# Routed experts on tiles of 256 tokens, with the up projection computed transposed

## What was changed

An expert tile is 256 tokens in place of 128. In the up projection w1 is stationary (128 by 128) and the transposed tokens are moving (256 columns), so the hidden values come out transposed. They come in eight chunks of 128 hidden units: 12 matmuls of 256 columns each, into one of four PSUM banks, and each chunk has semaphores of its own. ScalarE and VectorE split a chunk straight into hidt_h and hidt_l; the transposes of the hidden rows are gone. The down projection takes a chunk for both halves of the tile (6 matmuls of 512 columns), into two banks. TensorE's order is: three chunks down of tile t, then in turn a chunk up of t+1 and a chunk down of t, the input transposes of t+2 after chunk 5. x_in, xt_h and xt_l hold one tile of 256 tokens; y_sb now lies where the dense stage keeps xs, so that stage waits for the last store.

The diff cut to its core (left out: the routing steps in a new order, the choice of the first expert by the largest count, the shapes of the table, the padding rows):

```diff
-CAP = TOKENS + P
-CAPT = CAP // P
-SLOTS = TILES + EXPERTS
-SURE = TILES
+ET = 2 * P
+CAP = TOKENS + ET
+CAPT = CAP // ET
+SURE = TOKENS // ET
+SLOTS = SURE + EXPERTS
...
-        x_in = at("x_in", 57, [P, 2, ROW])
-        xt_h = at("xt_h", 135, [P, KD, P], F32R)
-        xt_l = at("xt_l", 137, [P, KD, P], F32R)
-        hid = at("hid", 42, [P, FF])
-        hidt_h = at("hidt_h", 139, [P, KF, P], F32R)
-        hidt_l = at("hidt_l", 46, [P, KF, P], F32R)
-        y_sb = at("y_sb", 50, [P, 2, DIM])
+        x_in = at("x_in", 58, [P, 2, ROW])
+        xt_h = at("xt_h", 135, [P, KD, ET], F32R)
+        xt_l = at("xt_l", 139, [P, KD, ET], F32R)
+        hidt_h = at("hidt_h", 42, [P, KF, ET], F32R)
+        hidt_l = at("hidt_l", 50, [P, KF, ET], F32R)
+        y_sb = at("y_sb", 128, [P, 2, DIM])
...
-        PX, PH, PT, PY = bank[0], bank[1:3], bank[3:5], bank[5]
+        PX, PU, PY = bank[0:2], bank[2:5] + [bank[6]], (bank[5], bank[7])
...
-            def tile(t, u, i, more):
+                sp.dma_start(x_in[:], x_sorted_v[tile]).then_inc(x_in_loaded, 16)
+
+            def tile(t, u, more, no_more):
                 def load(t2):
-                    sp.wait_ge(ex_transposed, t + 1)
-                    sp.wait_ge(meta_ready, t + 1)
-                    load_x(t2, u)
+                    sp.wait_ge(ex_transposed[1], t2)
+                    sp.wait_ge(meta_ready, t2)
+                    load_x(t2)
...
+            def tile(t, u, more, no_more):
+                for h in range(2):
+                    pool.wait_ge(y_ready[h], t + 1)
+                    pool.sem_inc(y_begun, 1)
+                    pool.indirect_dma_start(y_rows, bass.IndirectOffsetOnAxis(ap=meta[:, u, h, 0:1].bitcast(I32), axis=0),
+                                            y_sb[:, h, :], None).then_inc(y_stored, 16)
...
             def x_t_high(t):
-                act.wait_ge(ex_transposed, t + 1)
-                act.activation(xt_h[:].rearrange("p k i -> p (k i)"), PX[:], ACT.Copy).then_inc(ext_h, 1)
-
-            def hidden(t):
-                act.wait_ge(hid_done[0], t + 1)
-                act.activation(hid[:, 0:512], PH[0][:], ACT.Relu).then_inc(hid_ready[0], 1)
-
-            def hidden_t_high(t):
-                for j in range(2):
-                    act.wait_ge(hid_transposed[j], t + 1)
-                    act.activation(hidt_h[:, 4 * j:4 * j + 4, :].rearrange("p k i -> p (k i)"), PT[j][:], ACT.Copy)\
-                       .then_inc(hidt_h_ready[j], 1)
+                for h in range(2):
+                    act.wait_ge(ex_transposed[h], t + 1)
+                    if h == 0 and not (isinstance(t, int) and t == 0):
+                        act.wait_ge(up_done[KF - 1], t)
+                    act.activation(xt_h[:, 2 * h:2 * h + 2, :].rearrange("p k i -> p (k i)"), PX[h][:], ACT.Copy).then_inc(ext_h[h], 1)
+
+            def hidden_high(t, chunks):
+                for c in chunks:
+                    act.wait_ge(up_done[c], t + 1)
+                    if not (isinstance(t, int) and t == 0):
+                        act.wait_ge(down_done_e[c], t)
+                    act.activation(hidt_h[:, c, :], PU[c % 4][:, 0:ET], ACT.Relu).then_inc(hid_h_ready[c], 1)
...
+            def tile(t, u, more, no_more):
                 nxt = next_expert(t)
-                hidden(t)
-                swap(nxt, w1_raw, w1_loaded, w1_h, w1_h_ready, hid_done[1], t + 1)
-
-            def tile(t, u, i, more):
-                nxt = next_expert(t)
-                hidden_t_high(t)
-                more(1, next_hidden)
-                more(2, x_t_high)
+
+                def first_part(t1):
+                    x_t_high(t1)
+                    swap(nxt, w1_raw, w1_loaded, w1_h, piece1, w1_h_ready, up_done[KF - 1], t + 1)
+                    hidden_high(t1, range(5))
+
+                more(1, first_part)
+                swap(nxt, w2_raw, w2_loaded, w2_h, piece2, w2_h_ready, down_done_e[KF - 1], t + 1)
+                more(1, lambda t1: hidden_high(t1, range(5, KF)))
...
             def x_t_low(t):
+                for h in range(2):
+                    dve.wait_ge(ext_h[h], t + 1)
+                    half = slice(2 * h, 2 * h + 2)
+                    dve.tensor_tensor(xt_l[:, half, :].rearrange("p k i -> p (k i)"), PX[h][:],
+                                      xt_h[:, half, :].rearrange("p k i -> p (k i)"), ALU.subtract).then_inc(ext_l[h], 1)
+
+            def hidden_low(t, chunks):
+                for c in chunks:
+                    dve.wait_ge(hid_h_ready[c], t + 1)
+                    dve.scalar_tensor_tensor(out=hidt_l[:, c, :], in0=PU[c % 4][:, 0:ET], scalar=0.0, in1=hidt_h[:, c, :],
+                                             op0=ALU.max, op1=ALU.subtract).then_inc(hid_l_ready[c], 1)
...
             def copy_y(t, u):
...
+                    dve.wait_ge(y_stored, 32 * t)
+                for h in range(2):
+                    dve.tensor_scalar(y_sb[:, h, :], PY[h][:], meta[:, u, h, 1:2], None, ALU.mult).then_inc(y_ready[h], 1)
...
+                def first_part(t1):
+                    x_t_low(t1)
+                    swap(nxt, w1_raw, w1_h, w1_l, piece1, w1_h_ready, w1_l_ready)
+                    hidden_low(t1, range(2))
+                    copy_meta(t1, 1 - u)
+                    find_low(t1)
+                    hidden_low(t1, range(2, 5))
+
+                more(1, first_part)
+                copy_y(t, u)
+                swap(nxt, w2_raw, w2_h, w2_l, piece2, w2_h_ready, w2_l_ready)
+                more(1, lambda t1: hidden_low(t1, range(5, KF)))
...
             first_sum(0)
+            dve.wait_ge(y_stored, 32 * count)
...
-            def transpose_in(t, u, i):
-                pe.wait_ge(x_in_loaded[u], 16 * (i + 1))
-                if isinstance(t, int) and t == 0:
-
-                    pe.wait_ge(x_ready, TILES)
-                    for m in range(KD):
-                        ins = nc.tensor.transpose(PX_FIRST[m // 2][:, m % 2 * P:(m % 2 + 1) * P],
-                                                  x_in[:, u, m * P:(m + 1) * P], ident[:])
-                        if m % 2 == 1:
-                            ins.then_inc(first_x_half, 1)
-                    pe.sem_inc(ex_transposed, 1)
-                    return
-                pe.wait_ge(ext_l, t)
+            def transpose_in(t):
+                pe.wait_ge(x_in_loaded, 16 * (t + 1))
+                for half in range(2):
+                    if not (isinstance(t, int) and t == 0):
+                        pe.wait_ge(ext_l[half], t)
+                    for k in range(2):
+                        for h in range(2):
+                            ins = nc.tensor.transpose(PX[half][:, k * ET + h * P:k * ET + (h + 1) * P],
+                                                      x_in[:, h, (2 * half + k) * P:(2 * half + k + 1) * P], ident[:])
+                    ins.then_inc(ex_transposed[half], 1)
+
+            def up(t, c, seen):
+
+                if c >= 4:
+                    pe.wait_ge(hid_l_ready[c - 4], t + 1)
+                elif not (isinstance(t, int) and t == 0):
+                    pe.wait_ge(hid_l_ready[c + 4], t)
+                to = PU[c % 4][:, 0:ET]
+                rows = slice(c * P, (c + 1) * P)
+                if c % 2 == 0:
+                    pe.wait_ge(w1_h_ready, PIECES * seen + c // 2 + 1)
+                    pe.wait_ge(w1_l_ready, PIECES * seen + c // 2 + 1)
                 for m in range(KD):
-                    ins = nc.tensor.transpose(PX[:, m * P:(m + 1) * P], x_in[:, u, m * P:(m + 1) * P], ident[:])
-                ins.then_inc(ex_transposed, 1)
-
-            def expert_up(t):
-
+                    if c == 0 and m % 2 == 0:
+                        pe.wait_ge(ext_h[m // 2], t + 1)
+                        pe.wait_ge(ext_l[m // 2], t + 1)
+                    mm(to, w1_h[:, m, rows], xt_h[:, m, :], start=(m == 0), stop=False)
+                    mm(to, w1_h[:, m, rows], xt_l[:, m, :], start=False, stop=False)
+                    ins = mm(to, w1_l[:, m, rows], xt_h[:, m, :], start=False, stop=(m == KD - 1))
+                ins.then_inc(up_done[c], 1)
+
+            def down_e(t, c, seen):
+                if c == 0 and not (isinstance(t, int) and t == 0):
+                    for h in range(2):
+                        pe.wait_ge(y_ready[h], t)
+                pe.wait_ge(hid_h_ready[c], t + 1)
+                pe.wait_ge(hid_l_ready[c], t + 1)
+                if c % 2 == 0:
+                    pe.wait_ge(w2_h_ready, PIECES * seen + c // 2 + 1)
+                    pe.wait_ge(w2_l_ready, PIECES * seen + c // 2 + 1)
+                for h in range(2):
+                    rows = slice(h * P, (h + 1) * P)
+                    mm(PY[h][:], hidt_h[:, c, rows], w2_h[:, c, :], start=(c == 0), stop=False)
+                    mm(PY[h][:], hidt_h[:, c, rows], w2_l[:, c, :], start=False, stop=False)
+                    ins = mm(PY[h][:], hidt_l[:, c, rows], w2_h[:, c, :], start=False, stop=(c == KF - 1))
```

(176 more changed lines are left out.)

163 lines of the change are left out of this document (75 added, 88 removed).

## What the kernel has to compute

```python
def _moe_ref(x, modality_id, w_gate, modality_bias, w1, w2):
    # x: (4608, 512), w1: (8, 512, 1024), w2: (8, 1024, 512)
    logits = x @ w_gate + modality_bias[modality_id]
    e_idx = np.argmax(logits, axis=1)
    ...
    for e in range(E):
        mask = e_idx == e
        if not mask.any():
            continue
        h = np.maximum(x[mask] @ w1[e], 0.0)
        out[mask] = gate_w[mask, None] * (h @ w2[e])

def _moe2_ref(x, w_in, w_out):
    h = np.maximum(x @ w_in, 0.0)
    return h * h @ w_out
```

## Baseline

| | |
|---|---|
| Time, three runs | 1457.7 us median (1456.52 to 1458.84) |
| Time of the profiled execution, and its span | 1457.22 us, 1455.6 us |
| TensorE busy in the span | 1432.0 us (98%) |
| VectorE, ScalarE busy in the span | 833.3 us (57%), 535.5 us (37%) |
| Share of TensorE in the chain that ended last | 97% |
| Loads of the input of an expert tile (x_in) | 37 |
| Loads of expert weights (w1 or w2) | 4 |
| TensorE busy in the window 300 to 425.3 us (expert stage) | 125.30 of 125.3 us |
| TensorE busy from 425.3 to 440 us (weights of the second expert) | 14.70 of 14.70 us |
| Idle before the transposes of the hidden rows of tile 0, and after them | 1.34 us, 0.33 us |
| First matmul of the expert stage | starts at 208.40 us |
| Longest wait of TensorE at the start of the dense stage | 3.0 us, for a VectorE pass over xs |
| ScalarE pass over 128x512 out of PSUM into a high part (xt_h, hidt_h) | 594 to 598 ns |
| VectorE pass over 128x512 into a low part (xt_l) | 691 ns |
| VectorE pass that scales 128x512 of the result (y_sb) | 750 ns |

### One profiled run, no edit

One profiled execution on the slowest core, in us unless ns is written; L12 is line 12 of the kernel. 1 busy time (PEld: TensorE's weight loads), 2 busy tenths in 40 slices (PEclk: granted clock), 3 DMA queues, 4 the chain that ended last, 5 costly groups with the idle time before them and its releaser, 6 DMA issues.

```text
span 1455.6 us, 29001 instructions
## 1 busy us (share of the span) xinstructions
PE 1432.0 (98%) x10177; PEld 1249.2 (86%) x10178; DVE 833.3 (57%) x1902; ACT 535.5 (37%) x1077; POOL 121.0 (8%) x139
## 2 busy tenths in 40 slices
PE   8999989999999999998999999999999999999999
PEld 7888867888888888887889999999999999999997
DVE  5768775622225333334886575756657576575754
ACT  4445543311113111113454343433434343443433
POOL 4433321100000000000000000000000000000000
PEclk9999999999999999999999999999999999999999
DMA  8999826411111111114223131221313213131211
GB/s 197 235 251 234 205 105 218 160 44 44 44 44 44 44 44 44 44 35 128 87 58 109 52 109 50 67 88 45 115 46 99 59 52 109 44 109 51 76 56 59
DMA packets 169793, 134.66 MB, mean 93 GB/s; under 512 B 119149, under 2 KB 127505, under 8 KB 169681
## 3 DMA queue, kind: packets, MB, share of 16 engines
q1 hardware_dynamic: 160848, 105.33, 26.3%
q0 software_dynamic: 7952, 27.68, 5.0%
q10 hardware_dynamic: 880, 0.14, 0.1%
HBM read 102.26 MB, written 30.85 MB: 91 GB/s over the span
## 4 chain that ended last, share of the span: by engine, by line
PE 97%; DVE 1%; issue 1%; SPq 1%; ACT 0%; DMA 0%; ACTq 0%; DVEq 0%
PE bank L1433 89%; PE bank L1648 2%; PE bank L1457 1%; PE bank L1449 1%; PE bank L1479 1%; PE bank L1616 1%; PE bank L1690 1%; SPq L397 0%; DVE xs L1348 0%; PE bank L1440 0%; SPq L401 0%; DMA x_in<-x_sorted 0%; DMA x_sorted<-pad_rows 0%; PE bank L1779 0%; DVE onehot L975 0%
## 5 line engine op out<-in xcount | busy, mean ns | idle before, releaser
L1433 PEld LDWEIGHTS bank<-xs,w_up 128*128 128x128 f32 x3024 | 381.5, 192 | 15.9 <-ACT xs L846 2.3
L1433 PE MATMUL bank<-xs,w_up 128*128 128x256 f32 x3024 | 388.0, 284 | 3.9 <-DVE xs L1348 3.0
L1433 PE MATMUL bank<-wout_h,sq_h 128*128 128x512 f32 x576 | 226.5, 393 | 0.0
L1433 PE MATMUL bank<-wout_l,sq_h 128*128 128x512 f32 x576 | 225.9, 392 | 0.0
L1433 PE MATMUL bank<-wout_h,sq_l 128*128 128x512 f32 x576 | 224.4, 390 | 0.0
L1319 DVE TENSOR_TENSOR sq_l<-sq,sq_h 128x512 fp32r<-128x512 f32 x144 | 99.5, 691 | 128.3 <-ACT sq_h L829 127.1
L829 ACT ACTIVATE sq_h<-sq 128x512 fp32r<-128x512 f32 x144 | 91.1, 632 | 139.7 <-DVE sq L1331 137.4
L1263 DVE TENSOR_TENSOR wout_l<-wout_raw,wout_h 128x512 fp32r<-128x512 f32 x144 | 99.3, 690 | 71.8 <-ACT wout_h L797 71.3
L1433 PEld LDWEIGHTS bank<-wout_h,sq_l 128*128 128x128 f32 x576 | 108.3, 188 | 23.4
L1433 PEld LDWEIGHTS bank<-wout_h,sq_h 128*128 128x128 f32 x576 | 108.7, 189 | 18.4
L1433 PEld LDWEIGHTS bank<-wout_l,sq_h 128*128 128x128 f32 x576 | 108.7, 189 | 17.2
(11 more groups left out here) (218 smaller groups left out, 1972.8 us busy)
## 6 DMA issues: line engine op xcount, KB each, us to landing
wout_raw<-in_moe_w_out SPq DMA_DIRECT2D x144, 256.0 KB, 2.6
x_in<-x_sorted SPq DMA_DIRECT2D x37, 260.0 KB, 2.7
y_in<-y_rows SPq DMA_DIRECT2D x36, 256.0 KB, 4.1
out<-y_in SPq DMA_DIRECT2D x36, 256.0 KB, 2.2
qkv<-in_k SPq DMA_DIRECT2D x32, 256.0 KB, 4.1
qkv<-in_q SPq DMA_DIRECT2D x32, 256.0 KB
qkv<-in_v SPq DMA_DIRECT2D x32, 256.0 KB
w_raw<-in_moe_w POOLq DMA_DIRECT2D x4, 2048.0 KB, 11.8
```

Source lines behind the costliest of these rows:

```text
L1433: return nc.tensor.matmul(*args, skip_group_check=True, **kw)
```

## A guess before measuring

TensorE's work per token was taken to bound the expert stage: 9 us less for tiles, 1.5 to 2 us more at the edges, about 11 us in all. Forecast 1446.5 us, 8 times in 10 between 1441 and 1455.

## Timing with the edit

About level: a run takes 0.4% more time than it did.

| | before | after |
|---|---|---|
| Time, median of 5 runs | 1457.52 us (1456.52 to 1458.84) | 1463.1 us (1461.9 to 1464.05) |
| Ratio after/before, 95% interval | | 1.004 (1.0029 to 1.005) |
| Span of the profiled execution | 1455.6 us | 1461.6 us |
| First matmul of the expert stage starts | 208.40 us | 209.89 us |
| Scaling of the last tile's result (y_sb) starts | 671.90 us | 668.08 us |

The change made the kernel slower by 0.4%. The table splits the 6.0 us that the span grew by: 1.5 us more up to the first expert matmul, 5.3 us less in the expert stage (463.5 to 458.2 us), 9.8 us more from there to the end, where the diff changed no product.

The account below looks back on a forecast made before the run.

Parts of the forecast that it names:

- the edge to the dense stage: Ahead of the dense stage: the wait for the last store may cost 1 us.
- A premise: Expert stage: 37 tiles for 36 tiles' worth of tokens and two experts mean 19 tiles of 256.
- the work of a tile: TensorE, expert stage: a tile of 256 takes 23.4 us, 1.1 us less than two old tiles (24.5 us).
- The narrower matmuls: Up projection: matmuls of 256 columns take back 0.45 us of the 1.58 us that the removed transposes give.
- 9 us for the tiles: Expert stage: 37 x 12.26 = 453.6 us becomes 19 x 23.4 = 444.6 us.
- about 3.5 us for waits that go: Expert stage edges: the 1.95 us wait at the last tile and about 1.6 us behind the first up projection mostly go.
- the hand-overs stay hidden: Behind the last up chunk: ScalarE's about 1.5 us and VectorE's 0.7 us more hide behind three down chunks, 4.2 us.
- The prediction's way to slower: Expert stage: single-buffered input parts and hidden chunks hand over late, 1 us in each of 19 tiles, about 1466 us; slower 0.07.
- The start: First expert matmul: about 0.8 us later, as VectorE now finishes the routing first.

Follow-up runs that it names:

- the kernel with all three edits: Changed kernel with expert 6 first, w_in preparation in the middle of the tile, TensorE's tiles 4 to 15 as straight code: 1444.68 us, ratio 0.991.

## Looking back

### Why the prediction was wrong on the time and right on the tile

**The main cause.** The forecast was 1446.5 us, 11 us faster; the kernel took 1463.1 us, 5.6 us slower. The main cause of the slowdown, and the largest part of the miss, is at the start of the dense stage, where TensorE waited 8.34 us, and 0.40 us more, for the first rows of the expert result. The change picks another first expert (the one with most tokens in the first tiles, in place of that of one early token; the diff as cut does not show this line). This puts the smallest expert (370 tokens) last, and with tiles of 256 that expert is exactly the last two tiles. They hold tokens below 512, so the load of the first 512 result rows, issued 11 us before the scaling of the last result in the kernel before, was issued 5.7 us after it, behind every store. With the order alone altered, so that a large expert came last, the changed kernel took 1453.1 us, 0.3% under the kernel before. With the small expert last and tiles of 128 the kernel before kept its time (1457.0 us), so it takes both: the order and the larger tile.

**The step that failed: the edge to the dense stage.** The prediction gave it 1 us, for the wait until the last result is stored (y_sb had moved onto memory of that stage). That wait never showed: with the order altered, the waits there were 1.37 and 1.63 us, the same two as before (the 3.0 us listed for the kernel before as its longest wait are their sum), and from the scaling of the last result to the first up matmul of the dense stage it took 2.50 us against 2.23 us before. What it left out was the early load and its condition on the first tokens of the last two tiles, though the change altered what a tile holds and which expert comes first. With the late load those 2.23 us became 11.97 us, and from the scaling to the end of the span the kernel lost 9.8 us.

**A premise that was wrong and did no harm in the sum, by luck.** The prediction read four loads of 2 MB as two experts. They are two experts beside the first, whose weights come in 16 pieces on another queue; this is its line in the view of the DMA issues of the kernel before:

```profile
w_raw<-in_moe_w SPq DMA_DIRECT2D x16, 256.0 KB, 4.4
```

The count of 19 tiles came out right, since 8 + 9 + 2 = 19; 37 tiles of 128 for three experts could also have made 20 tiles of 256. But with three experts one could be small, and a small one at the end was the whole story.

**Right: the work of a tile.** The prediction summed 23.4 us for a tile of 256: 96 matmuls of 256 columns at 0.12 us, 48 of 512 columns at 0.231 us, 8 transposes in 0.75 us. In the kernel with all three edits the period was 23.38 us, against 2 x 12.26 us for two old tiles (the transposes took 0.79 us). The narrower matmuls took back part of what the removed transposes gave, as forecast. From the first expert matmul to the last scaling the stage shrank by 5.3 us, where the prediction had 9 us for the tiles and about 3.5 us for waits that go, 12.5 us in all. Those waits did go: the one of 1.95 us at the last tile and the two of 1.34 and 0.33 us behind the first up projection have no counterpart in the kernel after.

**Wrong: the hand-overs stay hidden.** The prediction compared about 2.2 us of ScalarE and VectorE work with a cover of 4.2 us. It summed only the passes of the hand-over and not what VectorE does ahead of them in program order: in tiles 1 to 3 that is a chunk of the next stage's weights, 3.8 us. TensorE stood for 1.34, 1.34 and 0.99 us. With this preparation moved to the middle of the tile the stalls were gone, and the ratio to the kernel before fell from 1.004 to 1.0015, about 4 us. The prediction's way to slower, 1 us of late hand-over in each of the 19 tiles and 1466 us, came near the measured 1463.1 us by coincidence: only three tiles waited, 3.7 us in all.

**Missed: the loop edge.** The prediction had no term for control flow. Eight gaps of 0.33 to 1.72 us without a releaser stood ahead of down matmuls, 5.2 us of idle time. With TensorE's loop written out, the five inside the loop were gone, and the ratio fell from 1.004 to 1.0014, about 4 us. The other three stand behind tests of the tile count, and no run removed them. That the kernel before showed none inside its loop fits the pace of what it had queued ahead of the edge: 24 down matmuls at 0.23 us each, where the changed kernel has 24 up matmuls at 0.12 us. That last link is argued, not shown. The Trainium skill (Advanced Engine Details and Errata, Control Flow Timing) puts a compare-and-branch at about 108 ns, and its section Engine Queue Depths gives TensorE a queue of 64; no run here measured a single branch or the queue. A queue counted in entries holds less time when its matmuls are shorter, which would fit the gaps.

**The start.** The first matmul was forecast 0.8 us later, and came 1.5 us later. Of this 1.15 us lie between the start of the input transposes and the first matmul, which takes 2.77 us and ends with a wait for the low part of the input, where the kernel before takes 1.62 us and waits for the high part. Another execution of the changed kernel had 2.72 us there. The start itself moves from one execution to the next (in that one the first matmul started at 207.20 us), so the rest of the 1.5 us is within what varies.

**The sum.** The prediction's terms make -10.7 us (-12.5 in the stage, +1 at the edge, +0.8 at the start). Against it stand 8.8 us at the edge to the dense stage, 7.2 us in the expert stage (3.7 us of waits behind the weight preparation, most of the rest in the gaps without a releaser) and 0.7 us at the start: 16.7 us, and -10.7 + 16.7 = 6.0 us, by which the span grew. This is a division of the measured difference and no test. The tests are the runs: the expert stage took 458.2 us in the changed kernel, 453.5 us with the weight preparation moved, 454.3 us with the loop written out and 450.6 us with all three edits, where the prediction's terms make 451.0 us. With all three the kernel took 1444.7 us, 12.5 us under the kernel before on the same chip (ratio 0.991, 0.9893 to 0.9926), near the 1446.5 us that was forecast for the change itself. That it comes so near is in part luck: three gaps of 2.7 us in all stay, which the forecast did not have, and a wait of 2.08 us for x_in that the kernel before has in its first tiles is gone, which the forecast did not count.

### What to carry to other kernels

When a tile grows or the order of the work changes, look for every decision that is made from the contents of a tile (an early load, a fast path) and ask which branch this input now takes; such a branch cost 9.8 us here where no product had changed. When a hand-over is costed, sum all that its engine does before it in program order, not only its own passes. A page's busy share that falls while the time rises says to list TensorE's idle gaps with their releasers: here three groups of them (8.7 us for y_in, 3.7 us for xt_l, 5.2 us without a releaser) make up the miss of 16.7 us and a little more, and three edits removed all but 2.7 us of them.

### What the runs showed of the hardware

- A loop edge or a test on TensorE is not always free: the time from the start of one matmul to the next grew from 0.12 to 0.84 us at the loop edge, and was 0.12 us in straight code. In the kernel before, with matmuls of 512 columns ahead of its loop edge, no such gap stood.
- Up matmuls of 256 columns started every 0.119 us (1.43 us for twelve) and down matmuls of 512 columns every 0.227 us late in a run (six from 649.95 to 651.31 us in the kernel before), both at the granted clock of 1.00, the upper level of 2.4 GHz. A line through the two has 0.42 ns per column and about 0.012 us per matmul, which is an estimate from these two paces. The Trainium skill (TensorE: Matmul & The Clock Gate, "Wait — 56ns, not 53.3ns?") has N divided by 2.4 GHz plus about 2.5 ns once warm; the slope agrees and the fixed part is larger in these traces, and the measurement decides.
- After the wait of 8.34 us the first 8 transposes took 1.97 us in place of 1.04 us. The granted clock was 0.50 from 676.2 to 678.6 us, while they ran, which is the lower level of 1.2 GHz, and 1.00 again from 680.05 to 684.2 us; before them TensorE had been idle since 667.9 us. So a wait at the edge of a stage cost more than its own length: 0.93 us on these transposes.
- The first matmuls of the expert stage run at the lower level too. In the kernel after, 27 matmuls of 256 columns from 209.89 to 215.58 us started every 0.21 us, at a granted clock of 0.50, in place of every 0.12 us; in the kernel before the granted clock was 0.52 from 208.4 to 212.0 us, and 9 matmuls of 512 columns took 3.7 us. Ahead of both TensorE had only a few short matmuls and transposes, with waits between. At the paces of the upper level (0.119 and 0.227 us) the two stretches would take 3.2 and 2.0 us, an estimate: the slow start costs 2.5 us after and 1.7 us before, and neither stands in a row of idle time.
